# First pair's tail and q ahead of its key sums, and output tails by two 64x64 products

**Profiler page.** How to read it: one execution, slowest core, us unless ns; L and a number is a source line. 1 busy time by engine, 2 the same in 40 slices (tenths; PEclk the granted TensorE clock), 3 DMA queues, 4 the chain that set the end, 5 groups by cost and what they waited for, 6 DMA issues and landing times.

```text
span 838.8 us, 17762 instructions
## 1 busy us (share of the span) xinstructions
PE 824.2 (98%) x7619; PEld 803.3 (96%) x7619; DVE 375.5 (45%) x641; ACT 295.4 (35%) x598; POOL 104.9 (13%) x74
## 2 busy tenths in 40 slices
PE   7999999999999999999999999999999999999997
PEld 5779999999999999999999999999999999999997
DVE  5667883578736786359654421221212212212111
ACT  3675753467434665345333212111112111111111
POOL 1511641003200032004200010100100100000000
PEclk9999999999999999999999999999999999999999
DMA  6756525185232821437535112012001101201101
GB/s 119 179 136 222 179 68 168 35 287 139 82 91 57 289 88 52 177 103 263 194 131 164 51 38 76 1 30 85 1 1 63 51 1 51 63 1 38 38 0 38
DMA packets 99197, 80.75 MB, mean 96 GB/s; under 512 B 63409, under 2 KB 86833, under 8 KB 97073
## 3 DMA queue, kind: packets, MB, share of 16 engines
q1 hardware_dynamic: 98368, 79.44, 31.0%
q10 hardware_dynamic: 752, 0.20, 0.1%
HBM read 61.79 MB, written 17.83 MB: 95 GB/s over the span
## 4 chain that ended last, share of the span: by engine, by line
PE 97%; DVE 1%; ACT 1%; issue 1%; ACTq 0%; DVEq 0%
PE qnb L1119 8%; PE qnb L1117 8%; PE qnb L1118 8%; PE mb L1117 7%; PE mb L1118 7%; PE mb L1119 7%; PE pjb L1119 6%; PE pjb L1117 6%; PE pjb L1118 6%; PE kvb L1124 5%; PE qnb L1124 4%; PE tpb L1117 2%; PE kvb L1119 2%; PE kvb L1117 2%; PE tpb L1119 2%; PE tpb L1118 2%
## 5 line engine op out<-in xcount | busy, mean ns | idle before, releaser
L1038 DVE SCALAR_TENSOR_TENSOR c_lo<-qnb,c_hi 128x384 fp32r<-128x384 f32 x94 | 52.4, 558 | 282.8 <-ACT c_hi L810 282.8
L810 ACT ACTIVATE c_hi<-qnb 128x384 fp32r<-128x384 f32 x94 | 46.3, 492 | 294.3 <-PE qnb L1119 290.4
L1117 PE MATMUL qnb<-u_hi,w_b 128*128 128x384 f32 x384 | 129.7, 338 | 0.0
L1119 PE MATMUL qnb<-u_hi,w_b 128*128 128x384 f32 x384 | 128.4, 334 | 0.0
L1118 PE MATMUL qnb<-u_lo,w_b 128*128 128x384 f32 x384 | 128.4, 334 | 0.0
L548 POOL TENSOR_TENSOR g_lo<-cv,g_hi 128x576 fp32r<-128x576 f32 x31 | 54.0, 1741 | 245.9 <-DVE g_hi L852 238.3
L1118 PEld LDWEIGHTS qnb<-u_lo,w_b 128*128 128x128 f32 x384 | 72.1, 188 | 0.0
L1117 PEld LDWEIGHTS qnb<-u_hi,w_b 128*128 128x128 f32 x384 | 72.1, 188 | 0.0
L1119 PEld LDWEIGHTS qnb<-u_hi,w_b 128*128 128x128 f32 x384 | 72.1, 188 | 0.0
L1117 PE MATMUL mb<-x_hi,winr 128*128 128x288 f32 x224 | 68.4, 306 | 0.1
L1118 PE MATMUL mb<-x_lo,winr 128*128 128x288 f32 x224 | 66.0, 295 | 0.0
(11 more groups left out here) (278 smaller groups left out, 1838.3 us busy)
## 6 DMA issues: line engine op xcount, KB each, us to landing
winr<-wi_dram SPq DMA_DIRECT2D x24, 512.0 KB, 4.9
woutr<-wo_dram SPq DMA_DIRECT2D x11, 1024.0 KB, 5.6
stage<-in_moe_w_ch_dram SPq DMA_DIRECT2D x32, 256.0 KB, 4.1
us<-u_dram SPq DMA_DIRECT2D x6, 768.0 KB, 4.8
ua<-u_dram SPq DMA_DIRECT2D x6, 768.0 KB, 4.7
qr<-in_q_dram SPq DMA_DIRECT2D x32, 128.0 KB, 3.0
vt<-in_v_dram SPq DMA_DIRECT2D x32, 128.0 KB, 3.2
wi_dram<-winr SPq DMA_DIRECT2D x8, 512.0 KB, 3.9
```

The costliest lines, as they stand in the source:

```text
L810: nc.scalar.activation(c_hi[:, j % CR, :], CH[j % 2][:, 0:TW], ACT.Relu).then_inc(s_chh, 1)
L1038: nc.vector.scalar_tensor_tensor(out=c_lo[:, j % CR, :], in0=CH[j % 2][:, 0:TW], scalar=0.0, in1=c_hi[:, j % CR, :].bitcast(F32), op0=ALU. ...
L1117: mm(o, a_hi, b_hi, start=start, stop=False)
L1119: return mm(o, a_lo, b_hi, start=False, stop=stop)
```

**Old kernel.**

| what | value |
|---|---|
| median of 3 runs | 838.63 us (838.49 to 840.66) |
| profiled execution, time / span | 840.61 us / 838.8 us |
| PE busy | 824.2 us (98%) |
| DVE / ACT / POOL busy | 375.5 (45%) / 295.4 (35%) / 104.9 (13%) us |
| chain of waits, share of PE | 97% |
| stretch 0 to 10 us: PE busy, granted clock | 6.22 us, 0.99 |
| stretch 10 to 20 us: PE busy, granted clock | 8.49 us, 0.84 |
| stretch 20 to 30 us: PE busy, granted clock | 9.48 us, 1.00 |
| stretch 40 to 50 us: PE busy, granted clock | 9.31 us, 1.00 |
| stretch 60 to 70 us: PE busy, granted clock | 9.99 us, 1.00 |

**Computes.**

```python
def phi(x):                                # attention with random features
    proj = einsum('bhsd,df->bhsf', x, w_phi)
    proj = proj - max(abs(proj), axis=-1, keepdims=True)
    return concatenate([exp(proj), exp(-proj)], axis=-1)
q_p, k_p = phi(q), phi(k)                  # q, k, v: 4 batches, 8 heads, 576 tokens, 64
kv = einsum('bhsf,bhsd->bhfd', k_p, v)
z = sum(k_p, axis=2)
x = (q_p @ kv) / (q_p @ z + 1e-6)          # heads side by side: (4, 576, 512)
h = maximum(x @ w_in, 0)                   # 512 -> 1024
g = h * sigmoid(conv3_over_tokens(h))
x = g @ w_out                              # 1024 -> 512
u = x + mixing_over_tokens(x, U, V)        # rank 32
out = u + maximum(u @ w_ch1, 0) @ w_ch2    # 512 -> 2048 -> 512
```

**Patch.** In the first pair (g = 0) three things move. ScalarE takes the exponentials of K0 and K1 in ticks 2 and 3, behind the copies of the tail's and q's transposes, where they stood in ticks 1 and 2 ahead of those copies. PE sums the first 256 keys of pair 0 in tick 3, behind the projection of the tail and the transposes of q, where it did so at the start of tick 2. Later pairs keep their order.

For the outputs of pairs 0, 1 and 2 (ticks 10, 15, 20, with attention alone), the last 64 tokens of both heads are transposed by two products of 64x64 with the identity, which put the heads into the two halves of the partitions and the same 64 columns, ahead of the other four transposes. ScalarE then copies them out in one instruction and VectorE subtracts in one, where one 128x128 transpose was followed by two of each.

```diff
--- before.py
+++ after.py
@@ -112,6 +112,10 @@
 
     def plain(kind, g):
         return kind != "o" and g < PLAIN
+
+    def quartered(g):
+
+        return PERIOD * g + T_OUT < MLP0 - 1
 
 
     XLN = {}
@@ -285,6 +289,13 @@
         PJ, QN, M = ps("pjb", [P, 2, 512]), ps("qnb", [P, 2, 512]), ps("mb", [P, 2, 512])
         KV = KVT[:, 0:4 * VW].rearrange("p (s h n) -> p s h n", s=2, h=2)
         OTAIL = KVT[:, 4 * VW:4 * VW + P]
+
+        def otail(g):
+
+            if quartered(g):
+                return [(slice(0, P), OTAIL[:, 0:TAIL])]
+            return [(rows, OTAIL[rows, rows]) for rows in HROWS]
+
         NUM = QN[:, :, 0:(TM + 1) * VW].rearrange("p h (t n) -> p h t n", n=VW)
 
         LASTB = [TP[:, :], KVT[:, :], QN[:, 0, :], QN[:, 1, :], PJ[:, 0, :], PJ[:, 1, :], M[:, 0, :], M[:, 1, :]]
@@ -649,8 +660,8 @@
                     if g >= XS:
                         act.wait_ge(s_hid, 2 * J1 * ((g - XS) // PAIRS + 1))
                     copy(x0_hi[:, g % XS, 0:MAIN], TP[:, :])
-                    for rows in HROWS:
-                        last = copy(x0_hi[rows, g % XS, MAIN:S], OTAIL[rows, rows])
+                    for rows, o in otail(g):
+                        last = copy(x0_hi[rows, g % XS, MAIN:S], o)
                     last.then_inc(s_xh, 1)
 
             def query_features(g, half):
@@ -747,8 +758,11 @@
                 use = tp_use(tick - 1)
                 if use is not None:
                     transposed_high(*use)
+
+                if tick in (K0 + 2, K1 + 2):
+                    key_features(0, tick - 2)
                 g, u = unit_at(tick - 1)
-                if b is None and g is not None and u == K0:
+                if b is None and g and u == K0:
                     key_features(g, u)
                 if (b, m) == (0, J1):
                     act.wait_ge(s_const_rdy, 2)
@@ -764,7 +778,7 @@
                 if m != J1 + 2:
                     mlp(b, m, 0)
                 g, u = unit_at(tick - 1)
-                if (b is not None or u != K0) and g is not None and u <= TL:
+                if (b is not None or u != K0) and g is not None and u <= TL and (g or u == TL):
                     key_features(g, u)
                 mlp(b, m, 1)
                 g = here(tick, 4)
@@ -894,8 +908,8 @@
                     last = sub(lo[:, :], TP[:, :], hi[:, :].bitcast(F32))
                 if kind == "o":
                     sub(x0_lo[:, g % XS, 0:MAIN], TP[:, :], x0_hi[:, g % XS, 0:MAIN].bitcast(F32))
-                    for rows in HROWS:
-                        last = sub(x0_lo[rows, g % XS, MAIN:S], OTAIL[rows, rows],
+                    for rows, o in otail(g):
+                        last = sub(x0_lo[rows, g % XS, MAIN:S], o,
                                    x0_hi[rows, g % XS, MAIN:S].bitcast(F32))
                 if kind == "t":
                     last = sub(xl_lo[:, :], TP[:, 0:P], xl_hi[:, :].bitcast(F32))
@@ -1146,9 +1160,13 @@
                 if kind == "o":
                     pe.wait_ge(s_num, g + 1)
                     pe.wait_ge(s_kvd, min(g + 2, NP))
+                    if quartered(g):
+                        for rows in HROWS:
+                            mm(OTAIL[rows, 0:TAIL], at[rows, g % 2, token_slot(TM), rows], ident[rows, rows], start=True, stop=True)
                     for t in range(TM):
                         last = nc.tensor.transpose(TP[:, t * P:(t + 1) * P], at[:, g % 2, token_slot(t), :], ident[:, :])
-                    last = nc.tensor.transpose(OTAIL, at[:, g % 2, token_slot(TM), :], ident[:, :])
+                    if not quartered(g):
+                        last = nc.tensor.transpose(OTAIL, at[:, g % 2, token_slot(TM), :], ident[:, :])
                 last.then_inc(s_tp, 1)
 
             def project_plain(g, u):
@@ -1365,7 +1383,7 @@
                         mm(QN[:, 0, 0:n], feat_t[:, 0, 0, :], feat_t[:, 0, :, :].rearrange("p s f -> p (s f)")[:, 0:n],
                            start=True, stop=True)
                 new = here(tick, K0 + 2)
-                if b is None and new is not None:
+                if b is None and new:
                     contract_k(new, K0)
                 for half in range(2):
                     g = here(tick, FM0 + half)
@@ -1380,7 +1398,7 @@
                     for half in range(0 if mlp_at(tick - 1)[0] is not None else 1, 2):
                         contract_q(g, half)
                 g = here(tick, K0 + 3)
-                if g is not None and mlp_at(tick - 1)[0] is not None:
+                if g is not None and (g == 0 or mlp_at(tick - 1)[0] is not None):
                     contract_k(g, K0)
                 g = here(tick, TL + 2)
                 if g is not None:
```

**Effect.** The kernel needs nearly the same time, 0.4% less.

The changed kernel took 836.86 us (median of 20 runs, 835.99 to 838.10), beside 840.23 us of the kernel before (20 runs, 838.20 to 842.47): a ratio of 0.996, 95% interval [0.995, 0.9969], or 3.4 us less. Its span is 834.6 us against 838.8.

What follows compares the result with a forecast made beforehand. TensorE was taken to set the time (chain of waits 97% PE). First pair 3.0 us plus output tails 0.75 made 3.75; 838.6 - 3.7 = 834.9, with 0.1 lost on the way 835.0 us, range 833.9 to 836.9.

Steps and rivals of the forecast that it cites:

- That microseconds gained early reach the end: Whole kernel: time saved early on TensorE shortens the total, unless a load or the GpSimd weight splits hold it; neither expected.
- The order at a given clock, 1.8 us: First pair: at the low clock the second key sums start at 13.8 us or a little before, against 15.55: 1.8 us.
- The clock: that the remaining gap of under 1 us would not let it fall: First pair, after the idle time: most likely no clock fall, about 1.5 us less; if it still falls, about 836.2 us.
- The output tails, 0.25 us for each of three pairs: Outputs of three pairs: one copy and one subtraction replace two of each, about 0.25 us a pair, 0.75 in all.
- That the two 64x64 products cost TensorE no more than the transpose: Output tails: the two 64x64 products take PE no more time than the transpose they replace.
- The way to the other side, loads too late for the earlier slots: Late q, v or next keys, later second exponentials and new gaps keep the clock low: 839.5 us; slower by over 0.3%: 0.04.

**Why the prediction was right.**

The forecast was 835.0 us, in a range of 833.9 to 836.9, from 838.6; the change measured -3.4 us (836.86 against 840.23 us, ratio 0.996 [0.995, 0.9969]) where -3.6 was forecast.

The agreement is better than the sum behind it, and in part luck. The forecast started from 838.6 us, the median of three runs of which two (838.63 and 838.49) lie where the kernel before takes its time at full clock, and subtracted 1.2 to 1.5 us for a fall of the clock that it had read from a profiled execution of 840.61 us. The time itself came out 1.9 us above the 835.0 us and only 0.04 us inside the range. That the difference fits all the same is because 20 runs of the kernel before gave a median of 840.23 us and not 838.6. At full clock the change is worth 2.3 us.

The main cause: in the first pair, TensorE stood idle for 2.01 us ahead of the first key sums, which wait for the exponentials, and for 0.78 us ahead of q's projection, which waits for ScalarE's copy of q. Both orders together let the tail's projection and q's transposes run in the first gap, and the key sums run over the copy of q; of 2.79 us of idle time about 0.99 are left. From the first tail's transpose to the second key sums the stretch went from 6.42 to 4.62 us at full clock: 1.80 us. With both orders and the old tails, the span counted from the first tail's transpose was 1.80 us shorter too (827.69 against 829.49 us). With TensorE's order alone the gap stayed (2.28 us, waiting for the copy) and the stretch shrank by 0.58 us; with ScalarE's alone the 2.02 us stayed and the times without a fall of the clock did not move (838.67 against 838.78 us beside them).

- *That microseconds gained early reach the end.* Right. At full clock and counted from the first tail's transpose, the span was shortened by (836.6 - 7.11) - (834.6 - 7.44) = 2.33 us, and the parts are 1.80 for the order and 0.53 for the tails.
- *The order at a given clock, 1.8 us.* Right, 1.80, though the forecast reckoned it with durations at the low clock (key sums of 2.00 us) and 1.80 is at full clock (1.15 us). With the 1.5 us for the clock the forecast's own terms come to 3.3 us, of which it counted 3.0; the two profiled executions differ by 7.84 - 4.62 = 3.22 us in this stretch.
- *The clock: that the remaining gap of under 1 us would not let it fall, and that this is worth about 1.5 us.* The mechanism was right: none of the 20 runs of the changed kernel had a mean granted clock below 0.998 or took over 841 us, nor any of 49 of its variants with the new order, nor any of 24 when three products whose results are not read filled the gap of the unchanged kernel and nothing in the first pair was moved. In the two traces of the unchanged kernel the fall cost 1.42 us. The step that failed is that every execution would gain this: 40 of 106 executions of the unchanged kernel had a mean clock of 0.997 or less (median 841.39 us), the others 0.998 or more (838.94), and a profiled one kept the full clock behind the same idle time. The one trace at hand was taken for what every execution does. So the median gains by the clock only as often as it would have fallen, and the changed kernel gains steadiness too: 2.1 us between its fastest and slowest of 20 runs, against 4.3.
- *The output tails, 0.25 us for each of three pairs.* The mechanism was right, the size too large: 0.17 a pair, 0.5 us in all (11.99 against 12.16 us from one tail's transpose to the next). TensorE's wait for the subtraction, ahead of the next tail's transpose, fell from 0.69 to 0.29 us, but the exponentials of the next keys end just after it and hold TensorE again. With two copies of 64 rows put back on top of the new products the wait was 0.70 again and the gain gone, so the products serve only to lay both tails side by side.
- *That the two 64x64 products cost TensorE no more than the transpose.* Right where attention is alone (1.33 against 1.34 us for the stretch around them), but not in general: used for all 16 outputs, among products in 128x128 tiles, they made the kernel slower by 2.0 us (838.88 against 836.86 us).
- *The way to the other side, loads too late for the earlier slots.* It did not happen: TensorE's transposes of q (at 8.99 us) and of the next keys (at 11.48 us) have no wait for a load.

The whole difference between the first profiled executions of the two kernels, 4.2 us, is made up of 1.80 (order), 0.53 (tails), 1.42 (fall of the clock), 0.23 (a stall in pair 2's q projection) and 0.27 (the tail's transpose at 7.44 instead of 7.71); together 4.25. Open is what the stall in that projection comes from. In seven of fourteen traces it made the projection 0.1 to 1.8 us longer, no semaphore ended it, and it stayed with a 512 KB load moved two ticks earlier. Where it splits the projection, it always stands behind TensorE's 592nd matmul record, whatever the variant put ahead of it. Not settled either is what the 16 executions of the unchanged kernel with a mean clock of 0.998 or more and 840.1 us or more had: 15 are at 0.998, which an execution with the fall may show as well as one without, and no one of them was profiled. Nor is it known why one execution falls and another does not; the three fallen traces had begun the first pair later (7.61 to 8.32 us) than the three with the same gap that did not fall (7.09 to 7.36).

**What to carry to other kernels.**

Before costing an idle time of TensorE, look at the granted clock behind it: the work after a gap of 2 us may run at half speed, and moving work into the gap can then return the time of that work and the cost of the fall besides (1.80 and 1.42 us here). Whether the clock falls can differ from one execution to the next, so one profile of the kernel before is one draw: do not subtract a cost read from a slow execution from the time of the fast ones. Compare enough runs, and read the clock in the stretch that matters; its mean over the execution also holds what happens at the end. To compare profiles, count from a fixed early instruction: between the two kernels at full clock the spans then differed by 2.33 us, which is what the parts add up to (1.80 and 0.53). An order that two engines share has to be turned on both: either side alone gained 0 to 0.6 us where both together gained 1.8.

**What was not expected of the hardware.**

- After 2.01 us of idle time TensorE went on at full clock in one execution, and after 2.02 us at 0.50 for more than 3 us in another of the same kernel.
- Small products put between those of full tiles cost more than their length: two products of 64x64 in place of a transpose of 128x128 made an output about 0.17 us longer each (2.0 us in the median over 13 outputs), while among other 64x64 products they cost nothing.
- A stall of TensorE of up to 1.8 us, which came and went between similar kernels and stood each time behind the same number of its own matmul records (592), even where the variant had moved that number to another product.
